# First channel product by one level of Strassen's method, from the third pair of unit blocks on

### What does this kernel compute?

```python
# attention (batch 2, 8 heads, 768 positions, 64 wide), window of 128 and 4 sinks -> x (2, 768, 512)
# gated layer: h = relu(x @ w_in); u * (w_spatial @ norm(v) + b) @ w_out        -> x (2, 768, 512)
def _moe2_ref(x, w_tok1, w_tok2, w_ch1, w_ch2):
    xt = x.transpose(0, 2, 1)
    h = np.maximum(xt @ w_tok1, 0.0) @ w_tok2
    u = x + h.transpose(0, 2, 1)                    # (2, 768, 512)
    h2 = np.maximum(u @ w_ch1, 0.0) @ w_ch2         # w_ch1 (512, 1536), w_ch2 (1536, 512)
    return (u + h2).astype(np.float32)
```

### What was edited?

The first two pairs of units (4 units of chunk 0) stay as they were. The other 16 pairs are each a 2x2 block product (2 blocks of hidden columns, 2 halves of the contraction, 2 halves of 256 tokens) computed with seven products instead of eight, each over 2 contraction blocks. Sums of weight blocks are made by GpSimd (again in every chunk, from newly loaded weights), with high parts by ScalarE; sums of inputs by VectorE, once a chunk. The seven products are added in PSUM where they can be, and between two parts of a pair VectorE makes three intermediate sums that leave PSUM; after the second part it makes the rest. The output buffer becomes double, for the sums need `out_sb` early.

```diff
-        units += [("h", c, f) for c in range(N_CHUNK) for f in range(NF)]
+        units += [("h", 0, f) for f in range(2 * N_PLAIN)]        # N_PLAIN = 2, NP = 6, N_PAIRS = 18, HC = 256
...
+            def product(out, weights, inputs, first):
+                for k in range(2):
+                    ins = three(out, weights[0][k], weights[1][k], inputs[0][k], inputs[1][k], first and k == 0, k == 1, True)
+                return ins
...
+            def part1(g):
...
+                pe.wait_ge(sw_ready, 2 * (g - N_PLAIN) + 2)
+                if p == 0 or g == N_PLAIN:
+                    pe.wait_ge(t_ready, 2 * c + 1)
+                product(m14[:, 0:HC], weight_block(2 * p, (0, 1)), input_block(c, (0, 1), 0), True)
+                product(m14[:, HC:CHUNK], weight_block(2 * p + 1, (2, 3)), input_sum(2), False).then_inc(m14_done, 1)
+                product(m56[:, 0:HC], weight_sum(g, 0), input_sum(0), True)
+                product(m56[:, HC:CHUNK], weight_sum(g, 1), input_sum(1), False).then_inc(part1_done, 1)
+
+            def part2(g):
...
+                pe.wait_ge(mid_ready, g - N_PLAIN + 1)
...
+                product(m12[:, 0:HC], weight_block(2 * p, (2, 3)), input_block(c, (2, 3), 0), False).then_inc(m2_done, 1)
+                product(m5376[:, 0:HC], weight_sum(g, 3), input_block(c, (2, 3), 1), False)
+                product(m5376[:, HC:CHUNK], weight_sum(g, 2), input_sum(3), False).then_inc(part2_done, 1)
...
+            for g in range(N_PLAIN, N_PAIRS):
+                if g % NP == 0:
+                    channel_down(g - 1, 0)
+                    part1(g)
+                    channel_down(g - 1, 1)
+                    part2(g)
+                else:
+                    part1(g)
+                    channel_down(g - 1, 0)
+                    part2(g)
+                    channel_down(g - 1, 1)
+            channel_down(N_PAIRS - 1, 0)
+            channel_down(N_PAIRS - 1, 1)
```

VectorE, ScalarE and GpSimd around it:

```diff
+            def mid_sums(g):
...
+                dve.wait_ge(m1_copied, n + 1)
+                dve.wait_ge(part1_done, n + 1)
+                dve.tensor_tensor(to[:, 0, :], m56[:, HC:CHUNK], to[:, 1, :], ALU.add)
+                dve.tensor_tensor(to[:, 2, :], m56[:, 0:HC], to[:, 1, :], ALU.add)
+                dve.tensor_tensor(to[:, 1, :], m14[:, HC:CHUNK], to[:, 1, :], ALU.add).then_inc(mid_ready, 1)
+
+            def hidden(g):
...
+                dve.wait_ge(part2_done, n + 1)
+                dve.tensor_tensor(to[:, 0:3:2, :], m5376[:, :].rearrange("p (i c) -> p i c", c=HC), to[:, 0:3:2, :],
+                                  ALU.add).then_inc(whole_ready, 1)
+                dve.tensor_tensor(to[:, 1, :], m5376[:, HC:CHUNK], to[:, 1, :], ALU.add).then_inc(whole_ready, 1)
...                 # then the low parts: 256, 256 and 512 columns, each after ScalarE's Relu (h_high), each counts h_ready
+            for g in range(N_PLAIN, N_PAIRS):
+                c, p = divmod(g, NP)
+                mid_sums(g)
+                if p == 0:
+                    finish(c - 1)
+                if p == NP - 1 and c + 1 < N_CHUNK:
+                    input_sums(c + 1)                       # three sums of 128x512
+                hidden(g)
+                if p == NP - 1 and c + 1 < N_CHUNK:
+                    last_input_sum(c + 1)
+                    input_sums_low(c + 1, slice(0, 3))      # 128x1536
+                    input_sums_low(c + 1, slice(3, 4))
+                if p in (2, 3) and c + 1 < N_CHUNK:
+                    input_again(c + 1, (0, 1) if p == 2 else (2, 3))
...
+            def sum_weights(n, g, k):                        # GpSimd
...
+                if g >= N_PLAIN + 2:
+                    pool.wait_ge(part2_done, g - N_PLAIN - 1)
+                pool.tensor_tensor(out[:, k, 0, :], a21, a22, ALU.add).then_inc(sw_step, 1)
+                pool.tensor_tensor(out[:, k, 2, :], a11, a21, ALU.subtract).then_inc(sw_summed, 1)
+                pool.wait_ge(sw_step, 2 * i + 1)
+                pool.tensor_tensor(out[:, k, 1, :], out[:, k, 0, :], a11, ALU.subtract).then_inc(sw_step, 1)
+                pool.wait_ge(sw_step, 2 * i + 2)
+                pool.tensor_tensor(out[:, k, 3, :], a12, out[:, k, 1, :], ALU.subtract).then_inc(w_lo_ready, 1)
+
+            def low_sums(n, g, k):
+                hi, lo, _, _ = pieces[n]
+                pool.wait_ge(sw_high, 2 * (g - N_PLAIN) + k + 1)
+                pool.tensor_tensor(lo, sw_raw[g % 2][:, k], hi, ALU.subtract).then_inc(sw_ready, 1)
```

More of the change, by code:

```diff
@@ L54 @@
 N_CHUNK = B * S // CHUNK
-N_HCH = 3
+HC = CHUNK // 2
+NP = NF // 2
+N_PAIRS = N_CHUNK * NP
+N_PLAIN = 2
 LAST_BLOCK = (N_CHUNK - 1, KT - 1)
@@ L177 @@
 E_ID = E_STAGE + 3 * 512
-COLS = E_ID + P
+E_S = E_ID + P
+COLS = E_S + 4 * 1024
 assert all(at % P == 0 for at in (A_V, A_PROBS, A_PT, A_PTS, A_CAT, A_X, B_X, X_SLOT, B_WIN, C_VN, D_U, E_V, E_STAGE, E_ID))
@@ L193 @@
 D_WT2_LO = D_U + 2 * B * (TOK // P) * DM
-D_HCH = D_U
-D_OUT = D_U + N_HCH * 2 * CHUNK
+A_T = A_WT1
+A_ST1 = A_WOUT + 3072
+D_OUT = D_U
+D_HCH_HI = D_OUT + 2 * KT * CHUNK
+D_ST0 = D_HCH_HI + 4 * CHUNK
+B_HCH_LO = B_UP + 2 * KT * B * S
 assert A_WT1 + 2 * NT * TOK <= A_BROW and A_BROW + S <= A_END
 assert 2 * KT * CH <= A_WT1
-assert B_WT2_HI + (TOK // P) * S <= C_VN and D_Y_F + NT // 2 * DM <= E_V + 2 * FH and D_OUT + KT * CHUNK <= E_V
+assert B_WT2_HI + (TOK // P) * S <= C_VN and D_Y_F + NT // 2 * DM <= E_V + 2 * FH and D_ST0 + 3 * HC <= E_STAGE
+assert A_ST1 >= 2 * KT * CH and A_ST1 + 3 * HC <= A_T and A_T + 16 * HC <= A_END and B_HCH_LO + 4 * CHUNK <= C_WC2
 def build(nc, qT, kT, kS, vL, vS_in, w_in, w_sp, b_sp, w_out, w_t1, w_t2, w_c1, w_c2, rel, key, params,
@@ L283, in build @@
         up_lo = at("up_lo", B_UP + KT * B * S, [KT, B * S], F32R)
-        hch_hi = at("hch_hi", D_HCH, [N_HCH, CHUNK], F32R)
-        hch_lo = at("hch_lo", D_HCH + N_HCH * CHUNK, [N_HCH, CHUNK], F32R)
-        out_sb = at("out_sb", D_OUT, [KT, CHUNK])
+        hch_hi = at("hch_hi", D_HCH_HI, [2, 4 * HC], F32R)
+        hch_lo = at("hch_lo", B_HCH_LO, [2, 4 * HC], F32R)
+        out_sb = [at(f"out_sb{i}", D_OUT + KT * CHUNK * i, [KT, CHUNK]) for i in range(2)]
+        st = [at(f"st{i}", (D_ST0, A_ST1)[i], [3, HC]) for i in range(2)]
+        t_hi = at("t_hi", A_T, [4, 2, HC], F32R)
+        t_lo = at("t_lo", A_T + 8 * HC, [4, 2, HC], F32R)
+        t_raw = at("t_raw", A_T + 8 * HC, [4, 2, HC])
+        sw_hi = [at(f"sw_hi{i}", E_S + 1024 * i, [2, 4, P], F32R) for i in range(2)]
+        sw_lo = [at(f"sw_lo{i}", E_S + 2048 + 1024 * i, [2, 4, P], F32R) for i in range(2)]
+        sw_raw = [at(f"sw_raw{i}", E_S + 2048 + 1024 * i, [2, 4, P]) for i in range(2)]
         vs_sb = v_sb
@@ L353, in build, with piece @@
         PH_P = (ready, index[("p", B - 1, 1, KT - 1)] + 1)
-        pieces, need = [], {}
-        def piece(name, hi, lo, src, phase):
+        PH_T = (ready, index[("t", B - 1, TOK // P - 1)] + 1)
+        pieces, need, kinds = [], {}, []
+        def piece(name, hi, lo, src, phase, kind="weight"):
             need[name] = len(pieces) + 1
             pieces.append((hi, lo, src, phase))
+            kinds.append(kind)
         for half in (1, 0):
@@ L384, in channel_down_pieces, with sum_pieces @@
             for f in range(first, last):
-                piece(f"wc2_{f}", wc2_hi[:, f:f + 1, :], wc2_lo[:, f:f + 1, :], w_c2[:, f:f + 1, :], PH_P)
+                piece(f"wc2_{f}", wc2_hi[:, f:f + 1, :], wc2_lo[:, f:f + 1, :], w_c2[:, f:f + 1, :], PH_T)
+        def sum_pieces(g):
+            p = g % NP
+            for k in range(2):
+                piece(f"sums{g}", sw_hi[g % 2][:, k], sw_lo[g % 2][:, k], w_c1[:, k:KT:2, 2 * P * p:2 * P * p + 2 * P], None, "sum")
         channel_up_pieces(0, PH_Y)
+        channel_down_pieces(0, 2 * N_PLAIN)
         channel_up_pieces(1, (ready, index[("p", 0, 1, KT - 1)] + 1))
-        channel_down_pieces(0, 3)
+        sum_pieces(N_PLAIN)
+        sum_pieces(N_PLAIN + 1)
         channel_up_pieces(2, PH_P)
-        channel_down_pieces(3, NF)
+        for p in range(N_PLAIN, NP):
+            channel_down_pieces(2 * p, 2 * p + 2)
+            sum_pieces(p + 2)
+        for g in range(NP + 2, N_PAIRS):
+            sum_pieces(g)
+        weight_n = {n: i for i, n in enumerate(n for n, kind in enumerate(kinds) if kind == "weight")}
+        sum_at = {n: (i // 2 + N_PLAIN, i % 2) for i, n in enumerate(n for n, kind in enumerate(kinds) if kind == "sum")}
         def staged(n):
-            tiles, cols = pieces[n][0].shape[1], pieces[n][0].shape[2]
+            tiles, cols = (2, 2 * P) if kinds[n] == "sum" else (pieces[n][0].shape[1], pieces[n][0].shape[2])
             return stage[:, n % 3, 0:tiles * cols].rearrange("p (t c) -> p t c", c=cols)
@@ L499, in _, with store @@
             sp.dma_start(brow[:, :], b_sp).then_inc(s_brow, 16)
-            for n in range(EARLY + 3, len(pieces)):
-                stage_in(n)
-            for c in range(N_CHUNK):
+            def store(c):
                 for d in range(KT):
```

(131 more changed lines are left out.)

58 lines of the change are left out of this document (48 added, 10 removed).

### Where does the old version spend its time?

The page is one execution under the profiler, slowest core; times in us unless marked ns, Lnnn a source line. Parts: engine busy times, 40 slices in busy tenths (PEclk is TensorE's granted clock), DMA queues, the critical chain, the costliest instruction groups (busy, mean ns, idle before and its releaser), DMA issues.

```text
span 493.7 us, 7887 instructions
## 1 busy us (share of the span) xinstructions
PE 483.6 (98%) x3022; PEld 418.7 (85%) x3022; DVE 208.4 (42%) x530; ACT 177.3 (36%) x367; POOL 158.4 (32%) x164
## 2 busy tenths in 40 slices
PE   6999999999999999999999999999999999999997
PEld 4877889889888899998888998888888888888885
DVE  6768875876674337653221341131131221311312
ACT  6888876776763432113431331010001000100110
POOL 4554563643342689205023079940000000000000
PEclk9999999999999999999999999999999999999999
DMA  6664333432301433102002034400020000200002
GB/s 215 229 191 153 108 102 114 128 123 78 96 2 49 120 122 101 33 1 80 0 3 84 1 86 127 129 23 0 1 86 1 0 0 1 85 1 0 1 0 85
DMA packets 19624, 34.08 MB, mean 69 GB/s; under 512 B 2304, under 2 KB 5376, under 8 KB 19584
## 3 DMA queue, kind: packets, MB, share of 16 engines
q1 hardware_dynamic: 19440, 33.55, 21.9%
q10 hardware_dynamic: 144, 0.00, 0.0%
HBM read 30.39 MB, written 3.15 MB: 68 GB/s over the span
## 4 chain that ended last, share of the span: by engine, by line
PE 94%; DVE 3%; issue 1%; ACT 1%; DMA 1%; DVEq 0%
PE bank L1016 26%; PE bank L1017 25%; PE bank L1018 25%; PE bank L1098 5%; PE bank L1055 4%; PE bank L1031 3%; PE bank L1032 2%; PE bank L1090 1%; PE bank L1071 1%; PE bank L1257 1%; DVE masked L831 1%; DMA par_i<-params 1%; PE bank L1063 0%; DVE x_lo L858 0%; DVE p_t L839 0%
## 5 line engine op out<-in xcount | busy, mean ns | idle before, releaser
L1005 DVE SCALAR_TENSOR_TENSOR hch_lo<-bank,hch_hi 128x512 fp32r<-128x512 f32 x36 | 24.9, 692 | 153.8 <-ACT hch_hi L773 153.8
L773 ACT ACTIVATE hch_hi<-bank 128x512 fp32r<-128x512 f32 x36 | 21.5, 598 | 169.0 <-PE bank L1018 169.0
L652 ACT ACTIVATE probs<-masked,small 128x288 f32<-128x288 f32 (+1 forms) x96 | 49.1, 512 | 32.7 <-DVE small L831 30.6
L1018 PE MATMUL bank<-up_hi,wc_lo 128*128 128x512 f32 x144 | 56.0, 389 | 0.0
L1017 PE MATMUL bank<-up_lo,wc_hi 128*128 128x512 f32 x144 | 56.0, 389 | 0.0
L1016 PE MATMUL bank<-hch_hi,wc_hi 128*128 128x512 f32 x144 | 56.0, 389 | 0.0
L1017 PE MATMUL bank<-hch_lo,wc_hi 128*128 128x512 f32 x144 | 56.0, 389 | 0.0
L1016 PE MATMUL bank<-up_hi,wc_hi 128*128 128x512 f32 x144 | 56.0, 389 | 0.0
L1018 PE MATMUL bank<-hch_hi,wc_lo 128*128 128x512 f32 x144 | 56.0, 389 | 0.0
L831 DVE CUSTOM_DVE_ANT_0 masked<-bank,masks 128x288 f32<-128x288 f32 (+1 forms) x96 | 40.7, 426 | 23.9 <-PE bank L1032 20.8
L541 POOL TENSOR_TENSOR k_lo<-k_raw,k_hi 128x512 fp32r<-128x512 f32 x23 | 29.7, 1293 | 60.9 <-ACT k_hi L609 60.9
(11 more groups left out here) (128 smaller groups left out, 1024.6 us busy)
## 6 DMA issues: line engine op xcount, KB each, us to landing
stage<-w_c SPq DMA_DIRECT2D x24, 256.0 KB, 2.7
k_raw<-kT SPq DMA_DIRECT2D x23, 256.0 KB, 2.7
q_raw<-qT SPq DMA_DIRECT2D x23, 256.0 KB, 3.2
v_sl<-vL SPq DMA_DIRECT2D x12, 264.0 KB, 3.3
outT<-out_sb SPq DMA_DIRECT2D x11, 256.0 KB, 2.1
stage<-w_sp SPq DMA_DIRECT2D x12, 192.0 KB, 2.5
stage<-w_in SPq DMA_DIRECT2D x8, 256.0 KB, 3.8
stage<-w_out SPq DMA_DIRECT2D x4, 256.0 KB, 3.2
```

The costliest lines, as they stand in the source:

```text
L652: act.activation(probs[:, n % N_PROB, 0:w], masked[:, n % N_MASKED, 0:w], ACT.Exp, bias=least[:, n % 8:n % 8 + 1], scale=-1.0).then_inc(ex ...
L773: act.activation(hch_hi[:, u[2] % N_HCH, :], bank[:, :], ACT.Relu).then_inc(hi_ready, 1)
L1005: dve.scalar_tensor_tensor(out=hch_lo[:, f % N_HCH, :], in0=bank[:, :], scalar=0.0, in1=hch_hi[:, f % N_HCH, :], op0=ALU.max, op1=ALU.subt ...
L1018: return pe.matmul(out, a_lo, b_hi, start=False, stop=last, skip_group_check=skip)
```

### How long did it take before?

| what | value |
| --- | --- |
| median of 3 runs | 494.93 us |
| the profiled execution's own time | 495.5 us |
| its span in the trace | 493.7 us |
| TensorE (PE) busy | 483.6 us (98%) |
| VectorE (DVE), ScalarE (ACT), GpSimd (POOL) busy | 208.4, 177.3, 158.4 us |
| granted TensorE clock | 1.00 in every stretch |
| share of TensorE in the chain that ended last | 94% |
| one weight load (PEld) of 128x128 in the channel stage | 188 ns |
| GpSimd subtraction `wc_lo<-stage,wc_hi`, 128x512 | 1,291 ns |
| busy from 425 to 450 us | PE 25.00, DVE 5.85, ACT 2.99, POOL 0.00 us |

### What did the forecast say?

The prediction took TensorE to bound the whole channel stage. From 494.9 us it took off 6.4 us for 16 pairs of narrower matmuls and added 0.5 us for new waits: 489.0 us, range 487.9 to 491.2.

### Did it help?

The edit hardly moved the run time (+0.3%).

The changed kernel took 496.38 us (median of 7 runs, 495.85 to 497.38) against 495.01 us for the kernel before (7 runs beside it): a ratio of 1.003, with a 95% interval of 1.0018 to 1.0041. It is 1.4 us slower. The profiled execution took 496.38 us; its span is 494.6 us, where the kernel before had 493.7 us.

The account below looks back on a forecast made before the run.

Parts of the forecast that it names:

- That TensorE bounds the stage: Channel stage: TensorE is busy in every stretch, never waits, and carries 94% of the chain of waits.
- The width term: Strassen pairs on TensorE: 42 matmuls of 256 columns at 120 ns, 5.04 us against 5.44, saving 6.4 us over 16 pairs.
- The strongest way to slower: TensorE at 256 columns: a 188 ns weight load sets the pace, 7.9 us a pair, kernel 534 us; given little chance.
- The step that failed: GpSimd's sums during each Strassen pair: about 6 us a pair, said to fit into 10.5 us.
- The allowance for new waits: New TensorE waits, chiefly at the two chunk turns: 0.5 us allowed for all.
- The durations of VectorE at the turn: Chunk turns: input sums' low parts, 1,536 columns, some 1.7 us, coming at about 5.5 us against 5.44 us of cover.

### Why was the prediction wrong?

The prediction was 489.0 us, in a range of 487.9 to 491.2 us, with 94% for faster. Measured were 496.38 us against 495.01 us before: slower by 1.4 us. In what follows pairs are counted from 0: pair 2 is the first Strassen pair, and pairs 2 to 5 lie in the first chunk.

**That TensorE bounds the stage** was right for the kernel before (busy in every stretch, no wait) and wrong for the kernel after. With the change GpSimd takes 10% of the chain of waits, and from 298 to 353 us it is busy for 53.54 of 55 us (26.88 us before). The step was argued from who had been idle before.

**The width term** (42 matmuls of 256 columns at 120 ns against 24 of 512 at 226.7 ns, 0.40 us a pair, 6.4 us in all) was right: the trace of the changed kernel shows starts 0.12 us apart. One remark on it was off: the fixed part of 18 more matmuls (18 x 13.3 ns = 0.24 us) eats three eighths of the 0.64 us that the columns save, not nearly half. The strongest way to slower that was named, that a weight load of 188 ns would set the pace, did not happen.

**The step that failed** is "GpSimd's sums, about 6 us a pair, fit into 10.5 us". It counts the sums alone, which is what GpSimd does in the later chunks, and holds them against a pair's period. In the first chunk GpSimd also splits `w_c1` and `w_c2`: a split is 0.6 and 1.3 us, and between the sums of pair 3 and those of pair 4 stand six of them (13.5 us). With the sums added it works without a gap: from the sums of one pair to those of the next it needs 11.4 to 11.9 us, more than the 10.5 us. Some 10.0 us of that would be left without contention with VectorE (an estimate from rows of the same trace), so the splits filled the room and the contention overran it. Its lateness reaches TensorE by ScalarE, which takes the sums' high parts in its own fixed order ahead of copies that the next matmuls need: ScalarE waited 21.1 us for GpSimd in the first chunk of the changed kernel (293 to 361 us), up to 4.1 us at a time.

**The allowance for new waits** was 0.5 us. The trace has 3.8 us before the first Strassen pair (a hold of 2.26 us, and 1.56 us from a clock at half afterwards), 3.1 us at the first chunk turn, 0.4 us at the second, and 0.9 us from 30 second-product blocks that take 2.75 us in place of 2.72 us. Together 8.2 us, more than the 6.4 us gained. The intermediate sums and the low parts of the other pairs fit as was said: TensorE waits nowhere else in the channel stage.

**The durations of VectorE at the turn** were priced at what rows with GpSimd idle show. Both the input sums and most low parts read two operands from SBUF, and GpSimd was then at work: 512 columns took up to 1.78 us in place of 0.69 us, and the 1,536 columns priced at 1.7 us took 2.0 us, while operations with one operand in PSUM kept 0.41 and 0.68 us beside them. The Trainium skill, page "SBUF — State Buffer", section "Who interferes with whom", states that a DVE instruction with two SBUF inputs contends with a GpSimd instruction that reads SBUF, and that one with at most one SBUF input, outside the 2-port modes, does not. The rows of this trace agree: 1.78 us with both inputs in SBUF, 0.68 us with one in PSUM, both for 512 columns.

**The main cause.** The change puts weight sums on GpSimd in the one chunk where it has no room for them (53.54 of 55 us busy, with sums and splits of 11.4 to 11.9 us a pair against TensorE's 10.5 us), and the order of TensorE's work stands behind it, by way of ScalarE. What shows it:

- Letting ScalarE take the input sums' high parts ahead of pair 3's weight sums, and nothing else, took away the wait before pair 2 and gave 496.93 us: a wait of 3.05 us stood in pair 3 instead, where ScalarE had waited 7.55 us for GpSimd's sums of pair 4. So the wait before pair 2 comes by ScalarE's order, and removing it alone gains nothing.
- With matmuls of no use in the wait before pair 2, the next matmuls ran at full clock and the kernel took 496.71 us; the channel stage took 197.13 us with and without them. The clock's 1.6 us was not what held the total.
- Leaving out VectorE's input sums of the later chunks took the waits at both turns away: 493.16 us.
- Leaving out GpSimd's weight sums from pair 4 on, with VectorE's work whole, took the waits at both turns away too: 492.75 us. VectorE's work there is too long only beside GpSimd's.
- Starting with four plain pairs in place of two, with everything computed, GpSimd's splits whole and its sums of two pairs fewer in the first chunk, and the orders of ScalarE and VectorE moved along, gave 490.95 us: faster than before by 0.8%, though two pairs fewer are reduced. GpSimd was then busy for 36.71 of the same 55 us.

Not settled: how much of the loss is the amount of GpSimd's work and how much its contention with VectorE, since the two were not run apart; a kernel that was to quiet GpSimd around the first turn only has no measurement. The trace shows both there. VectorE begins its intermediate sums 1.1 us later than at the second turn, by ScalarE's wait for GpSimd, and its next three input sums take 4.2 us in place of 2.1 us. Also not run is the plainest rival: ScalarE's copy for the intermediate sums put ahead of its wait for the next pair's weight sums, with GpSimd's work unchanged. Leaving out GpSimd's sums from pair 4 on together with the new order of ScalarE should have told whether that order is a fault by itself; it gave 493.1 us with a wait of 1.98 us in pair 3. Six splits, 13.0 us, still stood ahead of what was waited for, so it does not part the order from the load. Nor is it known which part of the gain with four plain pairs comes from the moved orders.

### What carries over to other kernels?

Before work is given to an engine that is idle on average, lay its queue out for the stretch where it is fullest, with what it already does there, and follow who waits for it in program order, for an engine in between passes the lateness on. Price an operation beside the engines that will be working then, and by where its operands lie. When a wait is removed and the time stays, the wait was not what held the time: look for what released the next one.

### What did the runs show of the hardware?

- Matmuls in a row cost their columns at 2.4 GHz plus some 13 ns at 256, 384 and 512 columns: 120, 173 and 227 ns between starts. The weight load, 188 ns in its own rows, hid behind all three.
- After the 2.1 us hold the granted clock of 312 to 316 us was 0.57 and 256-column matmuls started 0.21 us apart, which is the level of 1.2 GHz. In the kernel with the later chunks' input sums left out, a hold of 2.09 us at the same place was followed by the full clock. So such a hold can be followed by the half clock, and isn't always.
- The contention goes both ways: GpSimd's 0.46 us operations become 0.9 us, and VectorE's 0.69 us operations 0.98 to 1.78 us, in the same stretch.
- Blocks of 512-column matmuls that follow 256-column ones start with spacings of 0.23 to 0.24 us, 0.03 us more over 12. No run here explains it.
